# Three early products in the wait for normalization, the first two root-mean-squares on columns, and a third buffer of decayed queries

## The edit

Products P1 and P2 of features 0 and 1 (EARLY) are issued right after batch zero's attention, ahead of window 0, with the spreading matmul among them; before, feature 0's P1 came there as the window's first product. P1 and P2 of feature 1 go to the bank named SUM, and P1 is kept for later by a copy to p1_buf. For the first two halves (t of 0 and 1) the sums of squares are made as columns, three matmuls of one column a run in place of one of 384; the root and the reciprocal act on three columns; DVE multiplies the identity by them, and a matmul with ones spreads the result over the partitions in a bank of PSUM, from which DVE scales x. Decayed queries have three buffers, not two. The steps of attention stand at slightly other products, batch zero's first weight conversions two steps earlier, and three matmuls, not one, run at the start.

```diff
@@ -102,22 +102,31 @@
+    EARLY = ((0, P1), (1, P1), (0, P2), (1, P2))
+    FIRST = EARLY + tuple((n, i) for n in range(2) for i in (P7, P6, P5, P4, P3))
+
+    def done(n, i):
+        return FIRST.index((n, i)) + 1 if n < 2 else PRODUCTS * n + i + 1
+
     def last_point(m):
...
+    AHEAD = 3
     FIRST_STEP, LAST_STEP = 3, 17
...
-    DOUBLES = (6, 7, 8, 10, 11, 12, 13, 14, 15, 16, 17)
+    DOUBLES = (5, 6, 7, 8, 10, 11, 12, 13, 14, 15, 16)
     ENTRIES = [g for g in range(FIRST_STEP, LAST_STEP + 1) for _ in range(2 if g in DOUBLES else 1)]
...
-    SUM_AT, ROOT_AT, INVERT_AT, SCALE_AT = 14, 14, 15, (16, 17)
-    HI_AT_0 = {11: (0, 0), 12: (0, 1), 18: (1, 0), 21: (1, 1)}
-    LO_AT_0 = {12: (0, 0), 13: (0, 1)}
+    SUM_AT, ROOT_AT, INVERT_AT, SCALE_AT = 14, 14, (15, 16), (17, 18)
+    HI_AT_0 = {9: (0, 0), 10: (0, 1), 18: (1, 0), 21: (1, 1)}
+    LO_AT_0 = {10: (0, 0), 11: (0, 1)}
+    WARM = 3
+    SPREAD_AT = 17
     PARTS_HI_0, PARTS_LO_0 = (19, 20), (20, 21)
...
@@ -162,7 +174,7 @@
                     v_buf = sb(a, "v_buf", [P, 3, HC * P])
-                    q_dec = sb(a, "q_dec", [P, 2, HC, P])
+                    q_dec = sb(a, "q_dec", [P, AHEAD, HC, P])
                     probs = sb(a, "probs", [P, 2, 2 * P])
...
@@ -280,6 +295,9 @@
+        def x_bank(n):
+            return SUM if n == 1 else PX
+
         def loop(eng, n, step):
...
@@ -415,8 +433,9 @@
                 tokens = slice(r // NP * HC * P, (r // NP + 1) * HC * P)
-                sp.dma_start(q_dec[:, r % 2, :, :].rearrange("p c n -> p (c n)"),
-                             row(q_t[:, :, tokens], b * NP + r % NP)).then_inc(qd_loaded[r % 2], DMA)
+                s = run_slot(b, r)
+                sp.dma_start(q_dec[:, s, :, :].rearrange("p c n -> p (c n)"),
+                             row(q_t[:, :, tokens], b * NP + r % NP)).then_inc(qd_loaded[s], DMA)
...
@@ -424,13 +443,11 @@
                 sp.wait_ge(y_copied, b * BC + ch)
-                if r + 2 < RUNS:
-                    load_qd(b, r + 2)
-                elif b + 1 < B:
-                    load_qd(b + 1, r + 2 - RUNS)
                 if r + AHEAD < RUNS:
+                    load_qd(b, r + AHEAD)
                     load_run(b, r + AHEAD)
                 elif b + 1 < B:
+                    load_qd(b + 1, r + AHEAD - RUNS)
                     load_run(b + 1, r + AHEAD - RUNS)
...
@@ -479,6 +496,7 @@
             load_run(0, 2)
+            load_qd(0, 2)
             load_consts(sp, 4, CONSTS_4)
...
@@ -555,10 +573,10 @@
-                n = b * RUNS + r
-                pool.wait_ge(qd_loaded[r % 2], DMA * (n // 2 + 1))
+                n, s = b * RUNS + r, run_slot(b, r)
+                pool.wait_ge(qd_loaded[s], DMA * (n // AHEAD + 1))
                 pool.wait_ge(*last)
-                pool.tensor_tensor(q_dec[:, r % 2, :, :], q_dec[:, r % 2, :, :],
+                pool.tensor_tensor(q_dec[:, s, :, :], q_dec[:, s, :, :],
                                    q_decay_t[:, r % NP:r % NP + 1, :].to_broadcast([P, HC, P]),
...
@@ -570,7 +588,7 @@
                 if m == 0 and g == 3:
-                    pool.wait_ge(product_done, 3)
+                    pool.wait_ge(product_done, done(0, P7))
                     for r in range(2):
...
@@ -588,8 +606,8 @@
             decay_q(0, 1)
+            decay_q(0, 2)
             load_gv(1)
-            decay_q(0, 2)
             sum_gv(0)
...
@@ -649,7 +667,7 @@
                     mm = pe.matmul(psum[:, Y, 0:P], state[:, q, (c - 1) % 2, :],
-                                   q_dec[:, r % 2, i, :], start=False, stop=True, skip_group_check=True)
+                                   q_dec[:, s, i, :], start=False, stop=True, skip_group_check=True)
                 mm.then_inc(y_done, 1)
...
@@ -661,6 +679,8 @@
                     sum_run((ch - 2) // HC - 1)
+                if b == 0 and ch == SPREAD_AT:
+                    spread_inverse(0)
                 if b > 0 and ch == SUM_AT:
...
@@ -668,24 +688,44 @@
                 at_least(pe, rms_ready, h)
-                mm = pe.matmul(psum[:, SUM, 0:TB], ones[:], sq(h, q), start=q == 0, stop=q == NP - 1)
+                for i in range(HC):
+                    mm = pe.matmul(psum[:, SUM, TB + i:TB + i + 1], sq(h, q)[:, i * P:(i + 1) * P], ones[:, 0:1],
+                                   start=q == 0 and i == 0, stop=q == NP - 1, skip_group_check=True)
                 if q == NP - 1:
                     mm.then_inc(sum_done, 1)
+
+            def spread_inverse(t):
+                pe.wait_ge(rms_turned, t + 1)
+                at_least(pe, xn_ready, KC * t)
+                pe.matmul(psum[:, PV, 0:TB], ones[:], sq(t, 1), start=True, stop=True).then_inc(rms_spread, 1)
...
                 at_least(pe, rms_ready, t)
+                if t == 2:
+                    pe.wait_ge(silu1_ready, 2)
                 pe.matmul(psum[:, SUM, 0:TB], ones[:], sq(t % 2, 0), start=True, stop=True).then_inc(sum_done, 1)
...
                     sum_squares(2 * (m + 1) + 1)
+                if (n, i) not in EARLY:
+                    product(m, j, f, i)
+
+            def product(m, j, f, i):
+                n = first_quad(m) + j
                 if j == 0:
...
                     pe.wait_ge(gv_lo_ready, 2 * (f + 1))
-                if i == P1:
+                if n == 1 and i == P1:
+                    pe.wait_ge(rms_ready, 2)
+                elif n == 1 and i == P2:
+                    pe.wait_ge(p1_copied, 1)
+                elif n == 0 and i == P2:
+                    pe.wait_ge(xy_copied, 1)
+                elif i == P1:
                     at_least(pe, silu1_ready, n)
...
@@ -695,7 +735,7 @@
                     pe.wait_ge(c22_ready, n + 1)
-                dst = psum[:, {P1: PX, P2: PX, P7: PV, P4: PV}.get(i, PY), 0:TB]
+                dst = psum[:, {P1: x_bank(n), P2: x_bank(n), P7: PV, P4: PV}.get(i, PY), 0:TB]
                 hi, lo = slot(f)
...
@@ -707,10 +747,16 @@
             pe.wait_ge(consts_set, 4)
-            pe.matmul(psum[:, PY, 0:TB], ones[:], state[:].rearrange("p a b c -> p (a b c)")[:, 0:TB], start=True, stop=True)
+            for _ in range(WARM):
+                pe.matmul(psum[:, PY, 0:TB], ones[:], state[:].rearrange("p a b c -> p (a b c)")[:, 0:TB], start=True, stop=True)
             for ch in range(BC + 1):
...
             sum_run(RUNS - 1)
+            product(0, 0, 0, P1)
+            spread_inverse(1)
+            product(0, 1, 1, P1)
+            product(0, 0, 0, P2)
+            product(0, 1, 1, P2)
             windows(attention_step, point)
...
@@ -871,6 +917,10 @@
                 act.wait_ge(sum_done, t + 1)
+                if t < 2:
+                    act.activation(rms_col[:, t, :], psum[:, SUM, TB:TB + HC], ACT.Sqrt, bias=eps_col[:],
+                                   scale=1.0 / D).then_inc(rms_ready, 1)
+                    return
                 act.activation(sq(t % 2, 1), psum[:, SUM, 0:TB], ACT.Sqrt, bias=eps_col[:],
...
@@ -883,7 +933,8 @@
                     x_is_ready(act, m)
-                at_least(act, product_done, PRODUCTS * (first_quad(m) - 1) + p + 1)
+                if m > 0:
+                    act.wait_ge(product_done, done(first_quad(m) - 1, p))
                 act.activation(xo_hi[:, p, :, :], block_of(p), ACT.Copy).then_inc(xo_hi_ready, 1)
...
@@ -902,19 +953,25 @@
                 if i == P1:
-                    act.wait_ge(product_done, PRODUCTS * n + P1 + 1)
+                    act.wait_ge(product_done, done(n, P1))
                     at_least(act, silu2_ready, n)
-                    act.activation(psum[:, PY, 0:TB], psum[:, PX, 0:TB], ACT.Copy).then_inc(xy_copied, 1)
+                    if n == 1:
+                        act.wait_ge(p1_copied, 1)
+                    first = p1_buf[:] if n == 1 else psum[:, PX, 0:TB]
+                    act.activation(psum[:, PY, 0:TB], first, ACT.Copy).then_inc(xy_copied, 1)
+                    if n == 0:
+                        act.wait_ge(product_done, done(1, P1))
+                        act.activation(p1_buf[:], psum[:, SUM, 0:TB], ACT.Copy).then_inc(p1_copied, 1)
                 elif i == P7:
-                    act.wait_ge(product_done, PRODUCTS * n + P7 + 1)
+                    act.wait_ge(product_done, done(n, P7))
                     at_least(act, c22_ready, n)
...
                 elif i == P2:
-                    act.wait_ge(product_done, PRODUCTS * n + P2 + 1)
+                    act.wait_ge(product_done, done(n, P2))
                     at_least(act, act1_ready, n)
-                    act.activation(silu[:, 0, :], psum[:, PX, 0:TB], ACT.Silu).then_inc(silu1_ready, 1)
+                    act.activation(silu[:, 0, :], psum[:, x_bank(n), 0:TB], ACT.Silu).then_inc(silu1_ready, 1)
                 elif i == P3:
-                    act.wait_ge(product_done, PRODUCTS * n + P3 + 1)
+                    act.wait_ge(product_done, done(n, P3))
                     at_least(act, act2_ready, n)
...
@@ -1113,9 +1170,8 @@
```

(43 more changed lines are left out.)

## The program it belongs to

```python
# q, k, v: 4 batches, 8 heads, 768 tokens, 64 per head
for t in range(S):
    state = gamma * state + einsum(k[:, :, t], v[:, :, t])
    y[:, :, t] = scale * einsum(q[:, :, t], state)
x = y as 3072 tokens x 512
rms = np.sqrt(np.mean(x * x, axis=-1, keepdims=True) + 1e-06)
xn = x / rms * rms_g
g = xn @ w_gate                      # 512 x 1536
silu = g * (1.0 / (1.0 + np.exp(-g)))
val = xn @ w_val                     # 512 x 1536
x = silu * val @ w_out               # 1536 x 512
h = x @ w_in2                        # 512 x 1024
...                                  # softmax-gated layer norm of h, times w_out2
```

## Where the time went without the edit

| | |
|---|---|
| median of 3 runs | 1013.1 us (1012.91 to 1015.15) |
| the profiled execution's own time | 1015.05 us |
| its span | 1012.9 us |
| PE busy | 976.6 us, 96% of the span |
| DVE, ACT, POOL busy | 536.2, 489.6, 93.0 us |
| DMA | 103.33 MB, mean 102 GB/s |
| chain that ended last | PE 87%, DVE 6%, ACT 2%, issue 2%, DMA 2% |

### Its profile

How to read it: one execution, slowest core, us unless ns; L and a number is a source line. 1 busy time by engine, 2 the same in 40 slices (tenths; PEclk the granted TensorE clock), 3 DMA queues, 4 the chain that set the end, 5 groups by cost and what they waited for, 6 DMA issues and landing times.

```text
span 1012.9 us, 14709 instructions
## 1 busy us (share of the span) xinstructions
PE 976.6 (96%) x5310; PEld 832.1 (82%) x5310; DVE 536.2 (53%) x984; ACT 489.6 (48%) x874; POOL 93.0 (9%) x116
## 2 busy tenths in 40 slices
PE   7869899999999999999999999999999999999998
PEld 4557687786899999999998888888888888888886
DVE  3886786777778563636445651452353243253243
ACT  3555555455466442424334663563374264364255
POOL 4323202101124300000001000000000000000000
PEclk9989999999999999999999999999999999999999
DMA  8747536545142513131336020121111012012000
GB/s 256 209 137 209 175 123 203 150 148 173 72 180 105 192 60 113 55 117 50 139 143 226 10 85 32 42 72 52 41 62 62 23 50 92 0 62 94 11 21 32
DMA packets 69991, 103.33 MB, mean 102 GB/s; under 512 B 6576, under 2 KB 43824, under 8 KB 69936
## 3 DMA queue, kind: packets, MB, share of 16 engines
q1 hardware_dynamic: 65472, 88.31, 26.6%
q0 software_dynamic: 3744, 13.63, 3.9%
q10 hardware_dynamic: 720, 0.66, 0.3%
HBM read 71.12 MB, written 31.46 MB: 101 GB/s over the span
## 4 chain that ended last, share of the span: by engine, by line
PE 87%; DVE 6%; ACT 2%; issue 2%; DMA 2%; POOL 0%; SPq 0%; DVEq 0%; ACTq 0%; POOLq 0%
PE psum L304 14%; PE psum L306 14%; PE psum L305 14%; PE psum L702 11%; PE psum L705 10%; PE psum L704 10%; PE psum L617 3%; PE psum L651 3%; PE psum L754 2%; PE psum L641 2%; PE psum L630 2%; DVE t_raw L1135 1%; DVE x_tile L1144 1%; DMA q_dec<-q_t 1%; DMA kq_buf<-q_t 1%
## 5 line engine op out<-in xcount | busy, mean ns | idle before, releaser
L702 PE MATMUL psum<-xo_hi,w_hi 128*128 128x384 f32 x560 | 195.3, 349 | 11.5 <-DVE xo_lo L1167 7.4
L704 PE MATMUL psum<-xo_lo,w_hi 128*128 128x384 f32 x560 | 188.3, 336 | 0.0
L705 PE MATMUL psum<-xo_hi,w_lo 128*128 128x384 f32 x560 | 188.2, 336 | 0.0
L702 PEld LDWEIGHTS psum<-xo_hi,w_hi 128*128 128x128 f32 x560 | 105.9, 189 | 17.2 <-DVE xo_lo L1167 7.7
L304 PE MATMUL psum<-act_hi,w_out_hi 128*128 128x512 f32 x288 | 114.4, 397 | 0.1
L306 PE MATMUL psum<-act_hi,w_out_lo 128*128 128x512 f32 x288 | 112.4, 390 | 0.0
L305 PE MATMUL psum<-act_lo,w_out_hi 128*128 128x512 f32 x288 | 112.3, 390 | 0.0
L704 PEld LDWEIGHTS psum<-xo_lo,w_hi 128*128 128x128 f32 x560 | 106.0, 189 | 1.0
L705 PEld LDWEIGHTS psum<-xo_hi,w_lo 128*128 128x128 f32 x560 | 105.8, 189 | 0.0
L1253 DVE TENSOR_REDUCE neg_max<-h_buf 128x1 f32<-128x1024 f32 x24 | 29.3, 1220 | 93.5 <-ACT h_buf L961 93.4
L1172 DVE TENSOR_TENSOR act_lo<-act_raw,act_hi 128x512 fp32r<-128x512 f32 x72 | 48.1, 689 | 56.1 <-ACT act_hi L898 56.1
(11 more groups left out here) (102 smaller groups left out, 1803.4 us busy)
## 6 DMA issues: line engine op xcount, KB each, us to landing
act_dram<-act_buf SPq DMA_DIRECT2D x48, 384.0 KB, 2.3
act_raw<-act_dram SPq DMA_DIRECT2D x72, 256.0 KB, 2.8
w_raw<-weights POOLq DMA_DIRECT2D x26, 512.0 KB, 4.4
kq_buf<-k_t SPq DMA_DIRECT2D x32, 192.0 KB, 2.8
kq_buf<-q_t SPq DMA_DIRECT2D x64, 96.0 KB, 3.1
q_dec<-q_t SPq DMA_DIRECT2D x32, 192.0 KB, 2.8
x_dram<-x_tile SPq DMA_DIRECT2D x4, 1536.0 KB, 5.7
x_tile<-x_dram SPq DMA_DIRECT2D x4, 1536.0 KB, 7.6
```

The costliest lines, as they stand in the source:

```text
L702: pe.matmul(dst, hi[:, cols], xo_hi[:, i, kc, :], start=i in (P1, P7) and kc == 0, stop=False, skip_group_check=True)
L704: pe.matmul(dst, hi[:, cols], xo_lo[:, i, kc, :], start=False, stop=False, skip_group_check=True)
L705: mm = pe.matmul(dst, lo[:, cols], xo_hi[:, i, kc, :], start=False, stop=kc == HK - 1, skip_group_check=True)
```

## On the chip

About level: a run takes 0.26% less time than it did.

The changed kernel takes 1011.7 us (median of 15 executions, 1009.3 to 1013.3) where the kernel before takes 1013.1 us (15 executions, 1011.5 to 1017.9). The ratio is 0.9974, 95% interval 0.9963 to 0.9984, so it is faster by 2.6 us (1.6 to 3.7). 6.5 us were forecast, and the time lies outside the range of 1001.5 to 1011.

The account below looks back on a forecast made before the run. It took PE's 7.4 us wait at the end of batch zero's attention as what matters, with PE nearly full behind window zero; gains less losses summed to about minus 6.5 us, so 1006.5 us, range 1001.5 to 1011.

Parts of the forecast that it names:

- the three early products: End of batch zero's attention: three products fill PE's 7.4 us wait, taking 6.1 us out of window zero; estimated minus 5.7.
- waits in window zero: Window zero loses PE work that hid batch one's attention steps; waits for masked scores and fifth product's sum: plus 3.
- 13 slow passes: End of batch zero's attention: with PE busy throughout, about 13 passes at the lower clock become fast, minus 2.4 us.
- Third product at its old time: Behind batch zero's attention: diagonal product and 0.8 us spreading matmul replace the long reciprocal, so the start stays about equal.
- two more opening matmuls: Kernel's start: they end at about 8.9 us; if the clock is up by then, attention gains about 1 us.
- first half: Batch zero's attention: the first half's reciprocals, made by DVE between attention steps, shrink too, minus 1.5 to 2 us.
- the column sums: Sums on columns need six weight loads a run, perhaps 0.2 us more each, plus 1.5 us.
- The third buffer removes no wait that PE shows there: Window zero: the third buffer of decayed queries takes away no PE wait; no gain counted.

Follow-up runs that it names:

- the second comparison: Both kernels, before and changed, traced and timed once more with nothing changed in either: ratio 0.9974 (0.9959 to 0.9989).

## Review

### Why the prediction was wrong

The changed kernel is 2.6 us faster where 6.5 were forecast. By the traces that is about what windows one and two bring, 2.9 to 3.1 us that the forecast put at nothing; window zero, where it expected nearly the whole gain, is shorter by at most 1.7 us (88.2 and 88.6 us against 88.9 and 89.9). That the gain came out on the right side is in this sense luck.

**The main cause of the miss: the three early products were sized at twice what they take.** The prediction counted 3 x 6 x 0.34 = 6.1 us, taking the recorded length of a pass (one matmul instruction) for the time that it costs. Passes of 384 columns start 0.17 to 0.18 us apart at full clock (54.62 and 54.80 us in the trace), so the three products, 18 passes, are worth 3.1 us, and 5.8 us at the lower clock, where passes start 0.32 us apart. The Trainium skill says in "Perfetto Trace Analysis", section "Identifying the Most-Contended Engine", that TensorE's busy share is no good measure of how close it is to its peak, because its instructions are pipelined. That they are the trace shows too, with 0.34 us of length every 0.175 us. With the three products put back in their places, and all else of the change kept, the kernel took 1011.9 us, ratio 0.9981 against 0.9974: they bring 0.7 us by the time, within the noise, and 2.3 to 2.7 us in the traces of window zero, half of it in a stretch where only the kernel without them ran at the lower clock. The prediction had 5.7 us, and 2.4 on top for the clock.

**The early products opened a new wait.** The prediction allowed 3 us for waits in window zero, for masked scores and for the sum ahead of the fifth product (P5). That sum alone now costs a wait of 3.0 us in one trace and 1.9 in the other, since P2, which used to hide it, is made early. It is as long as it is because POOL multiplies batch one's queries at that moment: DVE's difference and low part take 1.77 and 1.75 us beside it. In the kernel before POOL waited for P6 with this and started at 65.20 us, when both were past or under way and took 0.95 and 0.96 us; the change lets it start behind P7, which now also runs at full clock. With POOL held back until the fifth product was done they again took 0.95 and 0.96 us, the wait fell to 0.3 us, and the fifth product started 2.2 us sooner. The Trainium skill states in "SBUF — State Buffer", section "SBUF: two separate sides", that DVE with two inputs in SBUF and a GpSimd operation that reads SBUF lock each other out of a shared pair of ports. By that rule DVE's operations wait for POOL's, and the trace agrees in direction, 0.8 us more an operation. It is not always DVE that is held up: without the early products the low part took 0.96 us though POOL's multiplications had begun 1.2 us before it. With POOL held back the time did not fall (ratio 0.9984, 0.9972 to 0.9995): by the third feature the attention steps of batch one and a stretch at the lower clock had taken the lead back. The size of this term was about right; what it stood against was half as large as thought.

**The clock gave nothing back.** The prediction expected 13 slow passes to become fast, minus 2.4 us, because PE would be busy throughout. By the distance between starts 13 passes would have been worth only 1.9 us (0.32 less 0.175 each). In the changed kernel the spreading matmul and some five passes from 51 us on run at 1.2 GHz although PE had been busy 7.64 of the 9 us from 40 us on and 1.98 of the 2 us from 49 us on, and the clock falls once more at 64.7 us, behind the new wait. In its second trace it is lower from 59.8 to 70 us. The mean granted clock of the executions was 0.9939 in the changed kernel against 0.9952 in 35 executions of the kernel before; in the second comparison 0.9940 against 0.9942. It did not rise. This step is refuted.

**Third product at its old time.** The prediction let P7, the product that waits for normalization, start when it did. It started 2.95 us sooner than in the first trace of before (57.96 and 60.91 us), and 1.0 sooner if the second traces are compared (58.47 and 59.44). Of the first figure 2.5 us were there at the last attention output. The diagonal and the spreading matmul save 0.3 to 1.05 us over the two long reciprocals, by whether that matmul runs at the lower clock. So normalization itself took about as long as it was expected to.

**Opening, first half and sums.** Minus 1 was forecast for two more opening matmuls that would end at 8.9 us; they end at 8.2. The fourth scores start 1.8 us sooner than in one trace of before (11.82 and 13.61 us) and 0.1 us than in the other (11.90), whose first transfers landed 1.0 us earlier. With one opening matmul the changed kernel took 1012.0 us, 0.7 us more by the ratios. For the first half minus 1.5 to 2, for the column sums plus 1.5 were forecast, a net of nought to minus 0.5; with root and sums on rows it took 1009.6 us, no more than with columns, and the traces have columns 0.5 us ahead between the first root and the last attention output. Together these terms were small, as forecast; the sums and the first half were not measured apart.

**The third buffer removes no wait that PE shows there.** That holds for window zero, but the prediction stopped there. In windows one and two the kernel before waits 1.9 us for decayed queries, in both traces, and the changed kernel not at all; all of PE's waits there fall from 6.2 to 2.8 us. From feature 2 to feature 12 the changed kernel takes 142.4 and 142.3 us, before 145.3 us. This is where most of the lead comes from that is measured, and the kernel before with only buffer and moved steps took 1012.2 us, ratio 0.9968. The buffer is not its cause: with two buffers and attention's old steps, and all else of the change kept, those waits are gone too and the kernel took 1010.1 us, ratio 0.9951. What the traces show in its place is that SP issues its loads in order behind the store of an activation. The change moved that store two products back (`if i == 4 and n > 0` in place of `i == 2`, a line that the diff shown ahead leaves out). The load of decayed queries went out 3.3 us after the outputs that free its buffer in the kernel before, right behind such a store, and 0.8 us after them with the store moved. Beside it the reciprocals stand in two pieces, not in one of 2.56 us. That store and those pieces were not tried alone, so that they are the cause is argued.

Two parts of the change that bring 3.2 and 5.0 us each by themselves bring 2.6 us together, not 8.2. Both contain the same store and pieces. And the third buffer and moved steps seem to cost something beside the rest: windows one and two take 71.1 and 71.0 us with them against 70.3 in both with two buffers and old steps, and window zero 88.2 to 88.6 against 87.1 us. Added to the kernel before they make window zero 1.6 to 2.6 us longer (91.5 us against 88.9 and 89.9), with a stretch at the lower clock in that trace.

**What stays open.** The traces of the changed kernel stand 4.4 us ahead on average of those of before (mean of 1007.3 and 1009.2 against 1012.9 and 1012.5), the timed executions 2.5 to 3. Part of the difference may be clock stretches in executions that were not traced; that is argued, not shown. At the start of the down projection PE waits 1.3 and 1.7 us for act_lo in the two traces of the changed kernel and at most 0.2 in before; it waits 1.7 us with one opening matmul and 2.0 with two buffers, but 0.4 without the early products, 0.3 with POOL held back and not at all with rows. What makes it was not tried. Whether third buffer and moved steps really cost 2.3 us rests on intervals that overlap and on the stretches of one trace.

### What to carry to other kernels

Price PE work by the distance between the starts of its passes, not by their recorded lengths, before filling a wait with it. When work is moved ahead out of a row of dependent products, ask which small sum it used to hide, and what another engine will start sooner and collide with. In a queue that waits in order, look at what stands ahead of a late load before giving it another buffer: here moving a store seems to have done what the buffer was for.

### What was not expected of the hardware

The granted clock fell to its lower level not only behind long idle stretches: in the changed kernel it fell at 51 us, when PE had been busy 7.64 of the 9 us from 40 us on and 1.98 of the 2 us behind those, and in the trace with two buffers in batch zero it was 0.50 from 25 to 30 us, behind 5 us of which PE was busy 3.3 and with no wait of over 1.3 us. Executions of one program differ by this: the kernel before has spans of 1009.5 to 1015.8 us over 35 executions, with 0.997 to 0.991 of mean clock. In return, the stretch from feature 12 to feature 47 takes 258.0 to 258.1 us in all ten traces: what sets them apart is made ahead of it and behind it.
